# The finished rows of a mixture-of-experts stage: halves split on GpSimd, store issued by ScalarE

**Profile.** The page is one execution under the profiler, slowest core; times in us unless marked ns, Lnnn a source line. Parts: engine busy times, 40 slices in busy tenths (PEclk is TensorE's granted clock), DMA queues, the critical chain, the costliest instruction groups (busy, mean ns, idle before and its releaser), DMA issues.

```text
span 1535.0 us, 29157 instructions
## 1 busy us (share of the span) xinstructions
PE 1282.0 (84%) x10275; PEld 1025.6 (67%) x10275; DVE 1009.2 (66%) x2758; ACT 522.6 (34%) x1146; POOL 307.2 (20%) x324
## 2 busy tenths in 40 slices
PE   7795897469898898889789952787999999989997
PEld 6673895248787687678668742555666676767676
DVE  5689437858676657667556568777867878774222
ACT  4435214313433434343333310222232323323443
POOL 5415225610000000000000000313141423323331
PEclk9896658779999898899999975788999999999999
DMA  8694726224445444444421101121212313122110
GB/s 290 213 384 162 293 103 240 97 77 132 145 159 172 158 153 152 158 150 155 138 98 41 38 15 55 42 73 45 73 52 73 109 33 101 35 93 93 48 49 24
DMA packets 59704, 181.18 MB, mean 118 GB/s; under 512 B 8656, under 2 KB 22864, under 8 KB 56496
## 3 DMA queue, kind: packets, MB, share of 16 engines
q1 hardware_dynamic: 48096, 148.08, 27.7%
q0 software_dynamic: 11472, 31.24, 6.3%
HBM read 128.38 MB, written 50.91 MB: 117 GB/s over the span
## 4 chain that ended last, share of the span: by engine, by line
PE 48%; DVE 21%; issue 4%; ACT 3%; DMA 3%; POOL 1%; SPq 0%; POOLq 0%; ACTq 0%; DVEq 0%
PE bank L949 12%; PE bank L868 11%; PE bank L888 10%; PE bank L931 8%; PE bank L963 3%; DVE arena L1241 2%; DMA w_halves<-arena 2%; DVE arena L1525 2%; DVE W L1769 2%; DVE arena L1744 2%; DVE arena L1567 2%; PE bank L973 1%; ACT arena L1130 1%; PE bank L855 1%; PE bank L916 1%
## 5 line engine op out<-in xcount | busy, mean ns | idle before, releaser
L868 PE MATMUL bank<-arena,W 128*128 128x256 f16 (+1 forms) x2256 | 262.3, 279 | 65.8 <-DVE arena L1488 65.8
L868 PEld LDWEIGHTS bank<-arena,W 128*128 x2256 | 217.7, 103 | 107.4 <-issue 71.4
L888 PE MATMUL bank<-W,arena 128*128 x2064 | 239.8, 276 | 0.0
L949 PE MATMUL bank<-W 128*128 128x256 f16 (+1 forms) x1920 | 236.3, 281 | 2.5 <-DVE W L1769 2.5
L931 PE MATMUL bank<-W 128*128 128x512 f16 (+1 forms) x1152 | 222.4, 346 | 1.7 <-DVE W L1769 1.2
L888 PEld LDWEIGHTS bank<-W,arena 128*128 128x128 f16 x2064 | 201.1, 98 | 30.6 <-issue 0.8
L949 PEld LDWEIGHTS bank<-W 128*128 128x128 f16 (+1 forms) x1920 | 189.4, 104 | 26.2 <-DVE W L1769 2.7
L1525 DVE SCALAR_TENSOR_TENSOR arena<-bank,arena 128x512 f16<-128x512 f32 (+1 forms) x188 | 116.2, 639 | 104.9 <-ACT arena L1103 104.8
L1769 DVE SCALAR_TENSOR_TENSOR W<-bank,W 128x512 f16<-128x512 f32 (+1 forms) x192 | 110.8, 593 | 112.4 <-ACT W L1164 111.9
L931 PEld LDWEIGHTS bank<-W 128*128 128x128 f16 x1152 | 108.1, 99 | 80.9 <-issue 4.8
L1956 POOL DMA_INDIRECT W<-rows_mixed,row_of x80 | 86.4, 1080 | 322.2 <-DVE row_of L1762 258.6
(11 more groups left out here) (279 smaller groups left out, 1598.9 us busy)
## 6 DMA issues: line engine op xcount, KB each, us to landing
arena<-w SPq DMA_DIRECT2D x64, 512.0 KB, 4.8
w_halves<-arena SPq DMA_DIRECT2D x32, 512.0 KB, 4.1
W<-w_halves SPq DMA_DIRECT2D x8, 2048.0 KB, 8.8
W<-w SPq DMA_DIRECT2D x6, 2048.0 KB, 12.2
arena<-rows_by_expert SPq DMA_DIRECT2D x39, 258.0 KB, 3.8
rows_mixed<-arena SPq DMA_DIRECT2D x39, 258.0 KB, 2.2
arena<-vT SPq DMA_DIRECT2D x9, 1024.0 KB, 6.6
W<-q SPq DMA_DIRECT2D x14, 640.0 KB, 4.5
```

The lines of the kernel that those rows point to most:

```text
L868: m = e.matmul(bank[c // 2][:, (c % 2) * 2 * P:(c % 2) * 2 * P + n], expert_w(i, wl * KC * FF + k_ * FF + c * P, P), x16[:, (xl * KC + k_) ...
L888: m = e.matmul(y_bank(i, t)[:, 0:CE], h[:, a:a + P], expert_w(i, W2H + (2 * c + wl) * CE, CE), start=(c == 0 and wl == 0 and hl == 0), sto ...
L949: m = e.matmul(yb[0:rows, 0:C], h2[:, a:a + rows], wb[:, 2 * HW + (2 * c + wl) * C:2 * HW + (2 * c + wl + 1) * C], start=(c == 0 and hl == ...
```

**Starting point.**

- median of three runs: 1536.9 us (1528.57 to 1537.59)
- the profiled execution: its time, its span: 1537.1 us, 1535.0 us
- TensorE matmuls busy: 1282.0 us, 84%
- VectorE busy: 1009.2 us, 66%
- ScalarE busy: 522.6 us, 34%
- GpSimd busy: 307.2 us, 20%
- mean granted TensorE clock: 0.890 of full speed
- DMA, mean over the span: 118 GB/s

**Reference program.**

```python
def reference(q, k, v, tau, moe_*, moe2_*):
    x = attn(q, k, v, tau).reshape(10112, 256)
    # first layer: 8 experts, 256 -> 1024 -> 256
    e_idx = argmax(x @ w_gate, axis=1)
    for e in range(8):
        ye = relu(x[e_idx == e] @ w1[e]) @ w2[e]
        out[e_idx == e] = gate_w * eom * ye
    x = out
    # second layer: rows are assigned in the order of their logits, 1264 per expert
    logits = x @ w_gate2
    for e in range(8):
        out[assigned == e] = relu(x[assigned == e] @ w1_2[e]) @ w2_2[e]
    return out
```

**Patch.** VectorE no longer computes the low half of the finished rows. ScalarE writes the scaled rows in float32 (`x2`), GpSimd copies them to float16 (the high half) and subtracts (the low half) into `x2_16`; both have two buffers, where `x2` had three. ScalarE, not SyncE, issues the store, two items later, behind the high halves of that item's hidden values. TensorE's `rows_out` waits for ScalarE's copy and VectorE's logits in place of VectorE's low half. GpSimd's eight maxima of weights over the partitions are interleaved with the splits. Three buffers of the later routing stage change places.

```diff
-    x2 = [r.take(2 * ROW2).rearrange("p (t w) -> p t w", t=2) for _ in range(3)]
+    x2 = [r.take(2 * C).rearrange("p (t w) -> p t w", t=2) for _ in range(2)]
+    x2_16 = [r.take(2 * ROW2).rearrange("p (t w) -> p t w", t=2) for _ in range(2)]
...
 # SyncE
-        def x2_store(o):
-            v, nt = ITEMS[o]
-            e.wait_ge(s_x2, o + 1)
-            e.wait_ge(s_row2, o + 1)
-            e.dma_start(x2_dram.rearrange("(p i) w -> p i w", p=P)[:, v:v + nt, :],
-                        x2[o % 3][:, 0:nt, :]).then_inc(t_x2[o % 3], 16)
-
-        for i in range(NI + 4):
-            if i < NI:
-                xs_load(i)
-            if i >= 4:
-                x2_store(i - 4)
+        for i in range(NI):
+            xs_load(i)
             for piece in prep_of(i - 4):
                 split_store(*piece)
             for piece in prep_of(i - 2):
...
 # TensorE, rows_out
             if free:
                 e.wait_ge(s_x2, free)
+                e.wait_ge(s_L, free)
...
 # ScalarE
+        def x2_store(o):
+            v, nt = ITEMS[o]
+            e.wait_ge(s_x2split, o + 1)
+            e.wait_ge(s_row2, o + 1)
+            e.dma_start(x2_dram.rearrange("(p i) w -> p i w", p=P)[:, v:v + nt, :],
+                        x2_16[o % 2][:, 0:nt, :]).then_inc(t_x2[o % 2], 16)
...
+            if i >= 2:
+                x2_store(i - 2)
             if i + 1 < NI:
                 rows_high(i + 1)
             if i >= 1:
...
                 e.wait_ge(s_y, o + 1)
-                if o >= 3:
-                    e.wait_ge(t_x2[o % 3], 16 * (o // 3))
                 if o >= 2:
-                    e.wait_ge(s_x2, o - 1)
+
+                    e.wait_ge(s_x2split, o - 1)
+                    e.wait_ge(s_row2, o - 1)
...
                 for t in range(nt):
-                    m = e.activation(row_half(x[:, t], 0), y_bank(o, t)[:, 0:C], ACT.Copy, scale=yc[:, 2, t:t + 1])
-                m.then_inc(s_y2high, 1)
+                    m = e.activation(x[:, t, :], y_bank(o, t)[:, 0:C], ACT.Copy, scale=yc[:, 2, t:t + 1])
+                m.then_inc(s_x2, 1)
...
 # VectorE, rows_mixed
-            e.wait_ge(s_y2high, o + 1)
-            for t in range(nt):
-                m = e.scalar_tensor_tensor(out=row_half(x[:, t], 1), in0=y_bank(o, t)[:, 0:C], scalar=yc[:, 2, t:t + 1],
-                                           in1=row_half(x[:, t], 0), op0=ALU.mult, op1=ALU.subtract)
-            m.then_inc(s_x2, 1)
...
 # GpSimd
-        for e_ in range(EX):
-            tops = weight_cols(1, e_)[0]
-            e.wait_ge(s_prep, [s_ for s_, x in enumerate(prep) if x == ("top", e_, 3)][0] + 1)
-            e.partition_all_reduce(tops, tops, P, RMAX).then_inc(s_allmax[1], 1)
+        for i in range(NI + 1):
+            for s_, kind, e_, n in prep_of(i - 1):
+                if (kind, n) == ("top", 3):
+                    tops = weight_cols(1, e_)[0]
+                    e.wait_ge(s_prep, s_ + 1)
+                    e.partition_all_reduce(tops, tops, P, RMAX).then_inc(s_allmax[1], 1)
+            if i >= 1:
+                o = i - 1
+                nt = ITEMS[o][1]
+                x, x16 = x2[o % 2][:, 0:nt, :], x2_16[o % 2]
+                e.wait_ge(s_x2, o + 1)
+                if o >= 2:
+                    e.wait_ge(t_x2[o % 2], 16 * (o // 2))
+                high, low = (x16[:, 0:nt, h * (C // 2):(h + 1) * (C // 2)].bitcast(F16) for h in range(2))
+                e.tensor_copy(high, x).then_inc(s_pool, own.up())
+                e.wait_ge(s_pool, own.n)
+                e.tensor_tensor(out=low, in0=x, in1=high, op=ALU.subtract).then_inc(s_x2split, 1)
```

More of the change, by code:

```diff
@@ L461, in program @@
     XS, XC = 3, 4
-    r = Room(arena, 6144, VT0)
+    r = Room(arena, 6144, VT0 - NTS * TE // 2)
     h16 = [r.take(2 * FC * 2 * P, F16) for _ in range(2)]
@@ L500, in program @@
     allow, off_c, room_c, list_s = r.take(1), r.take(1), r.take(1), r.take(2 * TE)
-    r = Room(arena, 6144, AWORDS - TW)
+    r = Room(arena, 6144, VT0 - NTS * TE // 2)
     to_slot = [r.take(P * n, F16).rearrange("p (s j) -> p s j", j=n)
                for n in (min(HOT, NTS - b * HOT) for b in range(HOTS))]
+    r = Room(arena, VT0, AWORDS - TW)
     to_tile = r.take(NTS * TE, F16).rearrange("p (t i) -> p t i", t=TE)
@@ L514, in program @@
     iota_s = attn[:, 0:P * HOT // 2].bitcast(F16).rearrange("p (s j) -> p s j", j=HOT)
-    iota_t = Room(arena, AWORDS - TW - NTS * TE // 2, AWORDS - TW).take(NTS * TE, F16).rearrange("p (t i) -> p t i", t=TE)
+    iota_t = Room(arena, VT0 - NTS * TE // 2, VT0).take(NTS * TE, F16).rearrange("p (t i) -> p t i", t=TE)
     ident_h = sb("ident_h", [P, P], F16)
@@ L542, in program @@
     t_qk, t_v, t_w, t_w2 = sems("t_qk", RING), sems("t_v", 2), sems("t_w", EX), sems("t_w2_", 3)
-    t_xr, t_xsl, t_x2 = sems("t_xr", XG), sems("t_xsl", XS), sems("t_x2_", 3)
+    t_xr, t_xsl, t_x2 = sems("t_xr", XG), sems("t_xsl", XS), sems("t_x2_", 2)
     t_x3 = [sems(f"t_x3_{i}_", GT) for i in range(3)]
@@ L568, in program @@
     s_count_ps, s_tail, s_table = sem("s_count_ps"), sem("s_tail"), sem("s_table")
-    s_xscaled, s_xT, s_xhigh, s_xlow, s_hid, s_hhigh, s_hlow, s_y, s_square2, s_yscale, s_y2high, s_row2, s_x2, s_L = (
+    s_xscaled, s_xT, s_xhigh, s_xlow, s_hid, s_hhigh, s_hlow, s_y, s_square2, s_yscale, s_x2split, s_row2, s_x2, s_L = (
         sem("s_xscaled"), sem("s_xT"), sem("s_xhigh"), sem("s_xlow"), sem("s_hid"), sem("s_hhigh"), sem("s_hlow"),
-        sem("s_y"), sem("s_square2"), sem("s_yscale"), sem("s_y2high"), sem("s_row2"), sem("s_x2"),
+        sem("s_y"), sem("s_square2"), sem("s_yscale"), sem("s_x2split"), sem("s_row2"), sem("s_x2"),
         sem("s_L"))
@@ L1109, in scalar_program @@
                 v, nt = ITEMS[o]
-                x, yc = x2[o % 3], ycol[o % 2]
+                x, yc = x2[o % 2], ycol[o % 2]
                 e.wait_ge(s_y, o + 1)
-                if o >= 3:
-                    e.wait_ge(t_x2[o % 3], 16 * (o // 3))
                 if o >= 2:
-                    e.wait_ge(s_x2, o - 1)
+                    e.wait_ge(s_x2split, o - 1)
+                    e.wait_ge(s_row2, o - 1)
                 for t in range(nt):
-                    m = e.activation(x[:, t, 0:C], y_bank(o, t)[:, 0:C], ACT.Square, accum_out=yc[:, 0, t:t + 1])
+                    m = e.activation(x[:, t, :], y_bank(o, t)[:, 0:C], ACT.Square, accum_out=yc[:, 0, t:t + 1])
                 m.then_inc(s_square2, 1)
@@ L1131, in scalar_program @@
                                  scale=weight_cols(1, e_)[2][:, q:q + 1].bitcast(F32)).then_inc(s_high[1], 1)
+        x2_store(NI - 1)
         def marked(g):
@@ L1492, in rows_mixed @@
             v, nt = ITEMS[o]
-            x, yc, f = x2[o % 3], ycol[o % 2], fac[o % XC]
+            x, yc, f = x2_16[o % 2], ycol[o % 2], fac[o % XC]
             e.wait_ge(s_square2, o + 1)
@@ L1730, in tiles_hot @@
                     e.wait_ge(s_x2, NI)
-                    for i in range(NI - 3, NI):
-                        e.wait_ge(t_x2[i % 3], 16 * (i // 3 + 1))
+                    for i in range(NI - 2, NI):
+                        e.wait_ge(t_x2[i % 2], 16 * (i // 2 + 1))
                 e.tensor_tensor(out=to_tile, in0=iota_t, in1=tile_f.unsqueeze(1).to_broadcast([P, TE, NTS]),
```

**Forecast.** TensorE's waits for VectorE's low halves, behind SyncE's queue, were taken to bound the first experts' stage. 54 us of waits plus 14 us of slow matmuls made 68 us: 1536.9 - 68 = 1469 us, range 1450 to 1500.

**Outcome.** Run time went down by 3.3%.

The kernel after takes 1482.66 us (median of four runs, 1479.85 to 1483.88), the kernel before 1535.18 us on the same chip: a ratio of 0.9666, 95% interval 0.9646 to 0.9687. The profiled execution has a span of 1482.2 us, 52.8 us less than before.

A forecast was written before the change was run, and what follows sets the result against it.

The forecast's parts named there:

- The chain: First experts' stage: rows' store holds weight-piece stores in SyncE's queue, ScalarE waits 5.09 us, TensorE 7.12 us; stores leave 6 us earlier.
- The slow matmuls behind a wait: First experts' stage: 2.48 us extra for each of about eight long waits, up to 20 us to gain, 14 counted.
- The relief of VectorE: First experts' stage: VectorE freed of two subtractions per pair and the wait for ScalarE ahead; no separate size given.
- The stages behind: After the first experts' stage: they start earlier and stay as they are.
- the waits: TensorE's waits before first-layer matmuls in the first experts' stage: of 65.8 us some 54 go.
- neither lies on the path: GpSimd's added copy and subtraction, and ScalarE's added issue per item, were claimed to be off the path.
- The split's own price: GpSimd's copy and subtraction: about 1.28 us each for a pair, on an engine idle there in some 11 us.
- the remainder: TensorE's waits expected to stay in the first experts' stage: a microsecond or two per expert.
- The way to the other side: GpSimd's passes over shared rows slow VectorE; new 2 us wait in each of 47 items, about 1560 us; slower: 0.03.

**Why the prediction was right, and which term was too large.**

The main cause of the 52.5 us (1535.18 to 1482.66 us, ratio 0.9666, interval 0.9646 to 0.9687) is the order of SyncE's queue. In the kernel before, the store of the finished rows stood in that queue ahead of the stores of the weight pieces, and the queue waited there for VectorE, 351.5 us in all (282.8 + 68.7). The sum is not the price, as SyncE waits for long after the change too (301.7 us ahead of its loads of pieces); the price lies in what stood ready behind the store. ScalarE waited 54.2 us for buffers of weight pieces, VectorE came late, and TensorE waited 65.8 us. With nothing but that order changed, the rows' store put behind the pieces' stores and loads, the kernel before took 1457.15 us, ratio 0.9528 (0.9505 to 0.9551): more than the whole change gained. With the store put back ahead of the pieces in the changed kernel, where it also waits for GpSimd, it took 1535.71 us, and nothing was left.

- The chain was read rightly: a wait of SyncE's queue for the rows, a late store of a weight piece, a wait of ScalarE, a wait of TensorE. After the change ScalarE waits no longer for these stores. The Trainium skill, page "DMA: Bandwidth & Descriptors", section "Anatomy of one DMA — SWDGE (gpsimd) path", says that "any semaphore wait happens on the issuing sequencer before dispatch". The trace agrees, with SyncE as the issuer: a piece that was finished at 725.25 us left only at about 732.11, behind the rows' store that waited until 731.73.
- The slow matmuls behind a wait were counted with 14 of up to 20 us; the hidden-layer matmuls got 13.5 us shorter (262.3 to 248.8), at a mean granted clock of 0.98 in most of the large items, where it had been 0.93. That the two numbers meet is partly luck: the 14 were to come with 54 us of waits, and only 36.5 us of waits went. Where the waits fell as far as was meant, to 11.5 to 12.7 us (with only SyncE's order changed, with the store issued later by ScalarE, and with the maxima left out), these matmuls got 20.0 to 21.6 us shorter, and the kernel took 1457 to 1459 us, less than the 1469 us forecast.
- The relief of VectorE, which the prediction named as a second help, was worth nothing that can be seen. With only SyncE's order changed, VectorE did the subtraction and waited 33.2 us ahead of it, and that kernel is as fast as the changed kernel with its store issued later by ScalarE or with its maxima left out, where GpSimd does the split (0.9528 against 0.9541 and 0.9522, with intervals that overlap).
- The stages behind stayed as they were, 627.0 us and 627.9 us.
- The term that was mis-sized is the waits: some 54 us of 65.8 were to go, and 36.5 went. The step behind it is "neither lies on the path", said of GpSimd's split and of ScalarE's store. The split's own price was about right: 1.16 us for the subtraction and 0.62 us for the copy of a pair, where 1.28 us each was taken from the nearest row. Not counted was that GpSimd also makes the maximum over the partitions once per expert, and pauses 7.1 to 7.8 us ahead of the next subtraction. ScalarE stood at the store that waits for it, 49.2 us in all, with the next rows' high halves behind it in its program, and TensorE waited 2.3 to 3.6 us in each of eight items (21.6 us together). With the store moved to the end of ScalarE's loop body the pauses stayed and the time was 1459.01 us, ratio 0.9541 (0.9523 to 0.9558); without the maxima the pauses vanished and it was 1457.47 us, ratio 0.9522 (0.9506 to 0.9538). In both, TensorE's waits were 11.5 and 11.6 us, the remainder that the prediction had meant to be left.
- The way to the other side, GpSimd's passes slowing VectorE, did not come: VectorE's low halves of the hidden values took 640 ns on average, 639 ns before.

So the change moved a wait rather than taking all of it: out of SyncE's queue, where it held the weight pieces, into ScalarE's program, where it held the next rows, in the eight items behind a maximum.

**What to carry to other kernels.**

A transfer that waits for late data belongs behind everything in its queue that is ready earlier and wanted sooner; to change the order in the queue may be all that is needed, and here it gave more than moving the store and the split to two other engines. When a store is moved into a computing engine's program, its wait moves along: put it where the engine has nothing more urgent behind it. When an idle engine is given work, look in its own rows for what else it runs in between, not at its busy share.

**What the runs showed of the hardware.**

GpSimd pauses when its work changes between the maximum over the partitions and a subtraction of two tensors. The pause shows as idle time that the lists of waits put down to nothing ("issue"): 7.1 to 7.8 us ahead of the first subtraction behind a maximum, and up to 8.3 us ahead of the maximum when a subtraction came before it. The view of the line shows what it begins with: two instructions MODIFY_POOL_CONFIG of some 10 ns each, 16 in all at the maxima and 16 at the subtractions. In one case they stand at 587.5 us, right behind the copy, and the subtraction starts at 594.72. A copy directly behind the maximum runs without a pause. In the kernel before, whose GpSimd ran only the maxima from 343 to 838 us, there is one pair, at 323.6 us, well ahead of the first maximum at 365.8, and each maximum began as soon as VectorE was done. With the maxima left out, the changed kernel has none at these lines and no pause.

The Trainium skill, page "GPSIMD Engine Reference", section "2.1 Instruction dispatch", says that the first call to a freshly loaded GpSimd kernel pays a load of about 6 us with no visible instruction in the profile. The pauses here are somewhat longer, and they came at every change, not only the first. That code is loaded in them is the page's account; the runs here show the instruction, the pause behind it, and that both vanish when the maxima are left out.
